# Attention groups two slots sooner in the loop, with four slots from scores to transposes and six to values

## What was changed

The function that gives the slots of a group's scores, transposes and values returns other numbers. All engines read their order from it: mask, exponentials and loads follow the scores' slot, the split of q and k comes three slots ahead of it, normalising and the split of v one slot behind it, the split of the transposes stands in the transposes' slot, and that of the attention's output in the values' slot.

```diff
 def batch_schedule(g):
 
-    scores = 14 + 3 * g
-    return scores, scores + 3, scores + 5
+    scores = 12 + 3 * g
+    return scores, scores + 4, scores + 6
```

## The computation

```python
scores = scale * np.matmul(q, k.transpose(0, 1, 3, 2))
# heads 0-3: 0 <= rel < 32; heads 4-7: 0 <= rel < 128 and rel % 4 == 0
scores = np.where(masks[None, :, :, :], scores, -1000000000.0)
attn = softmax(scores)               # max, exp, sum + 1e-9
x = np.matmul(attn, v)               # to [2304, 512]

h = x @ w_in                         # 512 -> 2048
x = np.maximum(0.01 * h, h) @ w_out  # 2048 -> 512

a, b = x @ w1, x @ w2                # 512 -> 1024, twice
out = (a * b @ w3) @ w_last          # 1024 -> 1024 -> 512
```

## Where the time went without the edit

| what | before |
|---|---|
| time, median of 3 | 846.87 us |
| time of the profiled execution | 846.32 us |
| its span | 844.4 us |
| TensorE matmul busy | 827.8 us (98%) |
| VectorE busy | 538.5 us (64%) |
| ScalarE busy | 349.5 us (41%) |
| GpSimd busy | 480.3 us (57%) |
| granted TensorE clock | 1.00 |

### One profiled run, no edit

The page is one execution under the profiler, slowest core; times in us unless marked ns, Lnnn a source line. Parts: engine busy times, 40 slices in busy tenths (PEclk is TensorE's granted clock), DMA queues, the critical chain, the costliest instruction groups (busy, mean ns, idle before and its releaser), DMA issues.

```text
span 844.4 us, 12098 instructions
## 1 busy us (share of the span) xinstructions
PE 827.8 (98%) x4160; PEld 677.6 (80%) x4160; DVE 538.5 (64%) x964; ACT 349.5 (41%) x969; POOL 480.3 (57%) x384
## 2 busy tenths in 40 slices
PE   7999999999999999999999999999999999999998
PEld 3555887888888878888888788888888888888887
DVE  2888578768963687788735877798378831145620
ACT  3785445455632454456424444555244400022211
POOL 5654666767764658777746777777433443233310
PEclk9999999999999999999999999999999999999999
DMA  9872653554343444445344444543522222212001
GB/s 235 245 205 83 200 151 105 151 151 133 102 138 113 141 127 129 139 136 139 109 127 125 128 135 138 151 128 100 150 63 63 63 71 68 63 50 76 1 19 57
DMA packets 59004, 99.36 MB, mean 118 GB/s; under 512 B 8768, under 2 KB 19008, under 8 KB 58944
## 3 DMA queue, kind: packets, MB, share of 16 engines
q1 hardware_dynamic: 54528, 93.87, 40.1%
q10 hardware_dynamic: 4416, 4.72, 1.6%
HBM read 91.75 MB, written 6.82 MB: 117 GB/s over the span
## 4 chain that ended last, share of the span: by engine, by line
PE 84%; DVE 9%; ACT 3%; issue 2%; POOL 1%; DMA 1%; SPq 0%; ACTq 0%; DVEq 0%; POOLq 0%
PE unit_ps L886 64%; PE score_ps L909 5%; PE unit_ps L848 3%; PE o_ps L835 3%; PE o_ps L909 2%; PE turn_ps L909 2%; PE score_ps L814 2%; ACT probs L645 2%; PE turn_ps L822 2%; DVE probs L482 1%; DVE stats L485 1%; DVE probs L479 1%; DVE probs L494 1%; DVE stats L490 1%; ACT qk_hi L624 1%
## 5 line engine op out<-in xcount | busy, mean ns | idle before, releaser
L397 POOL TENSOR_TENSOR w_lo<-w_raw,w_hi 128x512 fp32r<-128x512 f32 x224 | 322.9, 1452 | 213.1 <-DVE w_hi L465 201.9
L886 PE MATMUL unit_ps<-x_hi,w_hi 128*128 128x512 f32 x512 | 200.9, 392 | 0.0
L886 PE MATMUL unit_ps<-x_lo,w_hi 128*128 128x512 f32 x512 | 200.2, 391 | 0.0
L886 PE MATMUL unit_ps<-x_hi,w_lo 128*128 128x512 f32 x512 | 199.4, 389 | 0.0
L886 PE MATMUL unit_ps<-g_hi,w_hi 128*128 128x512 f32 x384 | 151.5, 395 | 0.0
L886 PE MATMUL unit_ps<-g_lo,w_hi 128*128 128x512 f32 x384 | 150.5, 392 | 0.0
L886 PE MATMUL unit_ps<-g_hi,w_lo 128*128 128x512 f32 x384 | 149.6, 390 | 0.0
L465 DVE CAST w_hi<-w_raw 128x512 fp32r<-128x512 f32 x218 | 115.2, 542 | 36.7 <-PE unit_ps L886 14.0
L415 POOL TENSOR_TENSOR qk_hi<-qk_raw,qk_hi 128x448 fp32r<-128x448 f32 x48 | 60.3, 1257 | 111.0 <-ACT qk_hi L624 111.0
L886 PEld LDWEIGHTS unit_ps<-x_hi,w_lo 128*128 128x128 f32 x512 | 96.2, 188 | 20.7
L886 PEld LDWEIGHTS unit_ps<-x_hi,w_hi 128*128 128x128 f32 x512 | 96.3, 188 | 18.5 <-issue 0.2
(11 more groups left out here) (105 smaller groups left out, 1234.2 us busy)
## 6 DMA issues: line engine op xcount, KB each, us to landing
w_raw<-w SPq DMA_DIRECT2D x80, 256.0 KB, 2.8
qk_raw<-attn_qk SPq DMA_DIRECT2D x96, 208.0 KB, 4.0
w_raw<-w_in SPq DMA_DIRECT2D x64, 256.0 KB, 2.7
w_raw<-w_out SPq DMA_DIRECT2D x64, 256.0 KB, 2.6
w_raw<-w_c SPq DMA_DIRECT2D x32, 256.0 KB, 2.6
v_raw<-attn_v SPq DMA_DIRECT2D x48, 128.0 KB, 3.7
out_t<-tmp ACTq DMA_DIRECT2D x16, 256.0 KB, 3.1
m_raw<-w_last SPq DMA_DIRECT2D x8, 256.0 KB, 8.0
```

Source lines behind the costliest of these rows:

```text
L397: pool.tensor_tensor(w_lo[:, slot, :], w_raw[:, raw_slot, :], w_hi[:, slot, :].bitcast(F32), ALU.subtract).then_inc(w_lo_made, 1)
L886: last = pe.matmul(unit_ps[u % BANKS][:], w[:, s % RING, cols], m[:, k0 + k, 0:MAIN], start=first and k == 0 and n == 0, stop=final and k ...
```

## Timing with the edit

The edit cost 6.5% of the run time.

The changed kernel took 902.12 us (median of 6 runs, 901.62 to 902.93) against 846.6 us before (6 runs): slower by a ratio of 1.0653, 95% interval 1.0642 to 1.0664, or 55.5 us.

What follows compares the result with a forecast made beforehand. TensorE's waits were taken to bound the kernel. Per batch, minus 1.6, plus 1.6 shifted, plus 0.6, plus 0.2 gave 0.8 us, 2.4 us in three batches: 849.2 us, range 843.0 to 852.0.

Steps and rivals of the forecast that it cites:

- the kernel is bound by TensorE's waits: Whole span: TensorE, busy 98%, sets the time; only its waits, 5.4 us in three loop batches, can move the end.
- the first transposes' wait goes with the fourth slot: First transposes of each batch's attention: their 1.6 us wait for normalised scores goes, minus 4.8 us in all.
- the rest of the attention keeps its pace, because groups stay three slots apart: Third group's scores: chain not shortened, score distance stays three slots; TensorE waits there instead, plus 1.6 us a batch.
- the kernel would be slower: Whole kernel: 849.2 us expected, 2.4 us more in three batches; chance of slower 0.43.
- a sooner start lengthens the backlog of the first groups: First groups: second mask moves to slot 15, a leaky step falls ahead, 0.6 us; later low parts 0.2 us a batch.
- the values could move for nothing: Values' slot in the attention: the sum by batch held no term for moving it.
- GpSimd and VectorE might collide less, the case in which it would be faster: VectorE's new places: fewer collisions, chain free sooner, the 4.8 us really go, 842.1 us; chance of faster 0.27.

## Review

### Why the prediction was wrong

**That the kernel is bound by TensorE's waits: right, but read too narrowly.** The waits did set the end. But TensorE at 98% says nothing of how near the next engine is: in the slots of the products VectorE was busy 36.56 of 40 us before. A step on it that waits 2 us or is stretched by 1 us had almost nowhere to go.

**That the first transposes' wait goes with the fourth slot: right.** The loop shows no such wait after the change. It was worth at most 4.8 us, as the prediction put it.

**That the rest of the attention keeps its pace, because groups stay three slots apart: the step that failed.** I followed the first three groups of a batch and summed 0.8 us for each batch. I did see that ScalarE's copy of the first transposes comes behind the next exponentials, but gave the later low parts an estimated 0.2 us a batch, once, and not a price for every group. What three slots between groups leave open is which steps of neighbouring groups fall into the same slot, and in which order an engine takes them. With transposes three slots behind their scores, a group's transposes share the slot of the next group's scores: ScalarE copies them while VectorE masks, and takes the exponentials after. With four slots the copy comes one step later, behind the next group's exponentials and the copy of q and k, and VectorE has the next normalising queued behind the split that waits for it. That closes a round of mask, exponentials, two copies, split and normalising, 10.84 us long in the output layer's slots where TensorE's three slots take 9.7 us, and every group of the three batches pays, not only the first: from one batch's first mask to the next batch's it took 192.3 us after and 174.0 us before.

**The main cause of the 55.5 us is this order, together with GpSimd's work at the new place.** In the new order normalising comes just after ScalarE's copy of q and k has given GpSimd its next subtractions, and all 12 multiplies of a batch take 1.51 to 1.65 us, where before 7 of 12 took 0.69 us. Moving both distances without the sooner start took 904.75 us. Moving the transposes' slot alone took 930.02 us. Putting normalising ahead of the split on VectorE, nothing else in the changed kernel, brought it from 902.12 to 872.59 us, and with the old start from 904.75 to 867.93 us. Cutting GpSimd's subtractions to 32 columns, the order left as it is and the rest of the low parts left out, brought it to 840.23 us, below the old kernel; that takes away the collisions that the old kernel had too. So, as far as this run shows, the order costs this time only together with the collisions; how much is wait and how much collision was not measured apart.

**That the kernel would be slower: right in sign, for another reason.** It was the likeliest of the three outcomes (0.43), but for 2.4 us in the first groups of the batches; that the sign came out as forecast is luck, for the 55.5 us come from what the sum left out.

**That a sooner start lengthens the backlog of the first groups: right in kind, too small.** I put it at 0.8 us a batch. With the start alone moved the kernel took 859.6 us, 12.5 us or 4.2 us a batch over the old one: two groups, not one, now wait for their normalised scores, up to 2.6 us.

**That the values could move for nothing: not seen.** They had no term in my sum, and alone they cost 18.3 us (865.35 us).

**That GpSimd and VectorE might collide less, the case in which it would be faster: the opposite.** The normalising multiply went from 1022 to 1446 ns on average, and VectorE's busy time from 538.5 to 590.6 us.

With normalising ahead of the split 25.6 us over the old kernel remain. With the old start put back as well 19.6 us remain, close to the 18.3 us of the values alone, so the start makes some 6 us of it there, though alone it cost 12.5 us. The pieces do not add, and the values' share was not tested in that kernel.

### What to carry to other kernels

A schedule with a fixed distance between groups is also a statement of which steps of neighbouring groups meet in one slot. When an offset changes, write out for one period what each in-order engine does, in its order, and follow the round from a step back to the same step of the next group; its length against the bounding engine's period tells the price, which every group pays. More slack between a producer and its consumer can cost time if the consumer's step then stands ahead of something that did not have to wait.

### What the runs showed of the hardware

The normalising multiply, with both inputs in SBUF, takes 0.69 us or, beside GpSimd, 1.5 to 1.7 us, while the split of the transposes, which has one input in PSUM, takes 0.54 to 0.56 us in every run, also beside GpSimd. The Trainium skill, "SBUF — State Buffer", section "Who interferes with whom", says that a VectorE instruction with two SBUF inputs contends with a GpSimd instruction that reads SBUF, and its section "SBUF: two separate sides" that the later of the two is blocked until the first is done. The trace after the change agrees. GpSimd's subtraction, timeline of 163 to 164 us:

```profile
163.10 1.30 POOL L397 TENSOR_TENSOR w_lo<-w_raw,w_hi 128x512 fp32r<-128x512 f32 x1
```

The multiply that starts 0.19 us after it, at 163.29 us, lasts 1.65 us and ends at 164.94 us, 0.54 us after the subtraction. The addition of 96x4 elements, which has one SBUF input and so is not of that kind, is held up here too: it lasts 0.97 instead of 0.17 us and ends with GpSimd's subtraction.

TensorE's waits cost more than their length. After one wait of 4.68 us for the last low part of x1, TensorE's timeline of 197.5 to 198.5 us and two windows, the first without a matmul (busy us of TensorE matmuls, weight loads, VectorE, ScalarE and GpSimd, then clock and DMA):

```profile
197.54 0.79 PE L886 MATMUL unit_ps<-x_hi,w_hi 128*128 128x512 f32 x1 [4.68 <-DVE x_lo L534]
198.13 0.63 PE L886 MATMUL unit_ps<-x_lo,w_hi 128*128 128x512 f32 x1
```

```profile
195.00:197.50 2.50, 0.00 (x0) 0.00 (x0) 2.43 (x5) 0.00 (x0) 2.42 (x2) 0.79 0.08 13
197.50:204.00 6.50, 6.46 (x22) 5.55 (x23) 3.42 (x6) 1.78 (x6) 2.62 (x3) 0.56 0.63 183
```

The granted clock over the next 6.5 us is 0.56 on average, for the most part the lower of its two levels, 1.2 GHz, and a 128x512 matmul there takes 0.63 instead of 0.39 us. The stretch of the loop with attention, 84.7 to 609.5 us before and 86.2 to 666.1 us after, has the same 2533 matmuls in both:

```profile
84.70:609.50 524.80, 519.07 (x2533) 431.64 (x2532) 375.01 (x685) 242.80 (x681) 359.86 (x279) 1.00 0.48 135
```

```profile
86.20:666.10 579.90, 536.50 (x2533) 439.91 (x2532) 425.81 (x685) 242.06 (x681) 363.86 (x279) 0.98 0.42 122
```

It grew by 55.1 us, all but 0.4 us of the loss: 37.7 us are added waits, and 17.4 us are TensorE's longer busy time for the same matmuls. The granted clock fell from 1.00 to 0.98 on average; that it makes all of the 17.4 us is not shown.
